# Decayed queries before the memory update on VectorE, memory matmuls before the scores on TensorE

### Which function is being tuned?

```python
for t in range(S):
    kt, vt, qt = (k[:, :, t], v[:, :, t], q[:, :, t])
    m_new = np.maximum(f_gate[:, :, t] + m, i_gate[:, :, t])
    f_stab = np.exp(f_gate[:, :, t] + m - m_new)
    i_stab = np.exp(i_gate[:, :, t] - m_new)
    m = m_new
    C = f_stab[:, :, None, None] * C + i_stab[:, :, None, None] * np.einsum('bhd,bhe->bhde', vt, kt)
    n = f_stab[:, :, None] * n + i_stab[:, :, None] * kt
    h_tilde = np.einsum('bhde,bhe->bhd', C, qt)
    nq = np.einsum('bhd,bhd->bh', n, qt)[:, :, None]
    denom = np.maximum(np.abs(nq), 1.0)
    o = 1.0 / (1.0 + np.exp(-o_gate[:, :, t]))
    y[:, :, t] = o * h_tilde / denom
# then, with x the tokens by 320 columns:
x = (x @ w_a) * (x @ w_b) @ w_out
p = domain_probs / (domain_probs.sum(-1, keepdims=True) + 1e-09)
out = sum(p[:, e:e + 1] * (np.maximum(x @ w1[e], 0.0) @ w2[e]) for e in range(4))
```

### What does the change do?

On TensorE, the memory matmuls `update(n)` move from behind the scores and query exponents of step n + 1 to right behind the own outputs of step n. On VectorE, the decayed queries of step n + 1 are written before the memory of step n in place of after it. The operations, tiles and waits are the same.

```diff
@@ PE, step(n)
                 own_outputs(n)
+                if n < STEPS - 2:
+                    update(n)
                 if more:
                     scores(n + 1)
                     query_exponents(n + 1)
-                if n < STEPS - 2:
-                    update(n)
-                elif more:
+                if more and n >= STEPS - 2:
                     turn_x(0)
-                else:
+                elif not more:
                     turn_x(2)
                     turn_x(3)
@@ DVE, step(n)
                     probabilities(n + 1, 1)
                 else:
                     x_lo(1)
+                if more:
+                    decayed_queries(n + 1)
                 if n < STEPS - 2:
                     update_memory(n)
-                if more:
-                    decayed_queries(n + 1)
```

### What did one profiled run look like?

One profiled execution on the slowest core, in us unless ns is written; L12 is line 12 of the kernel. 1 busy time (PEld: TensorE's weight loads), 2 busy tenths in 40 slices (PEclk: granted clock), 3 DMA queues, 4 the chain that ended last, 5 costly groups with the idle time before them and its releaser, 6 DMA issues.

```text
span 650.0 us, 10112 instructions
## 1 busy us (share of the span) xinstructions
PE 632.6 (97%) x3799; PEld 538.7 (83%) x3799; DVE 218.5 (34%) x408; ACT 166.2 (26%) x338; POOL 191.6 (29%) x182
## 2 busy tenths in 40 slices
PE   6899989999999999999999999999999999999997
PEld 3677768888788888888999898898989898998987
DVE  7345654333622242225132231313222231222222
ACT  7356642322321232223111111111111111111111
POOL 1468837818800000004830018500078000000000
PEclk9579999999999999999999999999999999999999
DMA  8546511302300000001310003200022000001011
GB/s 254 170 131 175 144 51 48 94 26 59 101 19 1 0 1 0 0 0 34 94 52 1 0 0 92 87 0 0 0 59 86 0 0 0 0 0 40 0 40 40
DMA packets 19816, 30.85 MB, mean 47 GB/s; under 512 B 3440, under 2 KB 12656, under 8 KB 19792
## 3 DMA queue, kind: packets, MB, share of 16 engines
q1 hardware_dynamic: 19664, 30.50, 15.9%
q10 hardware_dynamic: 128, 0.03, 0.0%
HBM read 28.43 MB, written 1.97 MB: 47 GB/s over the span
## 4 chain that ended last, share of the span: by engine, by line
PE 93%; DVE 4%; issue 1%; DMA 0%; ACT 0%; SPq 0%; DVEq 0%
PE bank L537 48%; PE bank L622 9%; PE bank L621 9%; PE bank L620 9%; PE bank L579 4%; PE bank L573 4%; PE bank L576 3%; PE bank L403 2%; PE bank L432 2%; PE bank L442 2%; DVE qd L835 1%; DVE mem L843 1%; DVE pr L828 1%; PE bank L513 1%; PE bank L506 0%
## 5 line engine op out<-in xcount | busy, mean ns | idle before, releaser
L537 PE MATMUL bank<-xx,wab 128*128 (+1 forms) x960 | 234.3, 395 | 1.3 <-DVE xx L852 1.3
L537 PEld LDWEIGHTS bank<-xx,wab 128*128 128x128 f32 x960 | 178.8, 188 | 42.5 <-DVE xx L852 1.6
L947 DVE SCALAR_TENSOR_TENSOR act_l<-bank,act_h 128x512 fp32r<-128x512 f32 x96 | 66.3, 691 | 237.2 <-ACT act_h L744 237.1
L744 ACT ACTIVATE act_h<-bank 128x512 fp32r<-128x512 f32 x96 | 57.4, 598 | 282.9 <-PE bank L622 216.5
L297 POOL TENSOR_TENSOR wab<-raw,zeros 128x768 fp32r<-128x768 f32 (+2 forms) x32 | 40.3, 1260 | 187.9 <-PE bank L579 120.9
L537 PE MATMUL bank<-xx,ex 128*128 x384 | 92.7, 391 | 0.0
L537 PEld LDWEIGHTS bank<-xx,ex 128*128 128x128 f32 x384 | 70.9, 188 | 13.4
L907 DVE TENSOR_TENSOR prod<-prod,bank 128x512 f32<-128x512 f32 x36 | 24.7, 686 | 105.0 <-PE bank L537 105.0
L621 PE MATMUL bank<-wab,act_h 128*128 128x320 f32 x192 | 59.4, 309 | 0.0
L622 PE MATMUL bank<-ex,act_l 128*128 128x320 f32 x192 | 59.3, 309 | 0.0
L622 PE MATMUL bank<-wab,act_l 128*128 128x320 f32 x192 | 59.3, 309 | 0.0
(11 more groups left out here) (113 smaller groups left out, 650.4 us busy)
## 6 DMA issues: line engine op xcount, KB each, us to landing
raw<-w SPq DMA_DIRECT2D x16, 320.0 KB, 3.0
raw<-w SPq DMA_DIRECT2D x16, 256.0 KB, 2.6
nat_s<-nat SPq DMA_DIRECT2D x12, 324.0 KB, 4.3
qk_s<-qk SPq DMA_DIRECT2D x24, 160.0 KB
raw<-w SPq DMA_DIRECT2D x16, 128.0 KB, 2.7
tok<-o_gate SPq DMA_DIRECT2D x3, 640.0 KB, 4.8
raw<-w_out SPq DMA_DIRECT2D x6, 320.0 KB, 3.0
raw<-w_a SPq DMA_DIRECT2D x4, 384.0 KB, 3.6
```

The source lines that it names most:

```text
L537: last = nc.tensor.matmul(psum, a, b, start=start and i == 0, stop=stop and i == len(passes) - 1)
L744: nc.scalar.activation(act_h[:, f % 2, :], bank[f % 4][:, :], ACT.Relu).then_inc(hh_ready, 1)
L947: nc.vector.scalar_tensor_tensor(act_l[:, f % 2, :], bank[f % 4][:, :], 0.0, act_h[:, f % 2, :].bitcast(F32), ALU.max, ALU.subtract).then_ ...
```

### How fast was the old version?

| | |
|---|---|
| time before, median of 3 runs | 651.13 us |
| lowest and highest of them | 644.97 and 653.23 us |
| span of the profiled execution, which is its own time | 650.0 us |
| PE busy | 632.6 us (97%) |
| DVE busy | 218.5 us (34%) |
| ACT busy | 166.2 us (26%) |
| POOL busy | 191.6 us (29%) |
| chain that ended last | PE 93%, DVE 4%, issue 1% |

### Did it help?

The kernel now needs 0.6% less time.

The changed kernel takes 647.62 us (median of 20 executions, 642.32 to 650.38) beside 652.03 us for the kernel before (20 executions, 644.97 to 656.72): ratio 0.994, 95% interval 0.992 to 0.996. That is 4.4 us, a small but measured gain. The ratios in this document leave out executions over 1.5% above the fastest of their kernel, so they are not exactly the quotients of the medians beside them. The profiled execution has a span of 645.5 us (650.0 before) at a mean granted clock of 0.991 (0.984 before).

The account below looks back on a forecast made before the run. Prediction: a steady attention step is bound by a TensorE-VectorE ring, the matrix stage untouched. Eight steps give -2.5 us, step 0 +0.7: -1.8 us, about 649.3 us; stated 649.0 us, range 644.5 to 653.0.

Parts of the forecast that it names:

- The ring through TensorE and VectorE bounds a steady step: Attention, 2.4 GHz: carried outputs, own outputs, scores, probability products, memory update and decayed queries release the next carried outputs; net 0.31 us a step.
- The memory update off the ring saves 0.75 us: VectorE, steady attention step: writing the decayed queries first takes the memory update's 0.75 us off the path.
- The memory matmuls on the ring cost 0.44 us: TensorE, steady attention step: memory matmuls, formerly hidden in TensorE's wait, now stand on the path for about 0.44 us.
- At 1.2 GHz the order is free, so eight steps gain, -2.5 us: Attention: at 1.2 GHz TensorE is busy 12.85 of 12.90 us, so no gain; steps 2 to 9 gain, -2.5 us.
- TensorE's own work sets a floor of 5.41 us: Steady attention step: TensorE idles only 0.41 us before the carried outputs, so a step cannot fall below 5.41 us; 5.5 expected.
- Step 0 loses 0.7 us: Step 0 of attention: memory matmuls, 0.71 us at this clock, precede the scores and delay VectorE's ucol copy: +0.7 us.
- The spread of the times is the length of the slow clock: Whole kernel: the earlier runs' spread, 645 to 653 us, was taken to be how long the slow clock lasts.
- The strongest way to the other side: Step 0's longer pause keeps 1.2 GHz one step more, 9.7 us for 5.8: +3.9 us, about 653 us; no separate chance.

### Why was the prediction right, and what it mis-sized?

The forecast was 649.0 us, 1.8 to 2.1 us under the kernel before, within 644.5 to 653.0, and "within 2%" at 0.97. The measured 647.62 us lies inside, and the direction was right; the gain was 4.4 us, about twice the forecast. **The main cause is the shorter step: with the memory update taken off the path that releases the next carried outputs, a steady step takes 5.47 us in place of 5.82.** With the clock held at 2.4 GHz by extra matmuls the two kernels took 645.37 and 642.44 us, a difference of 2.9 us. The rest of the gain, 1.5 us by this pair and about 1.9 us by the clock readings, goes with the clock: 32 executions of the changed kernel had a mean granted clock of 0.9909 and 87 of the kernel before 0.9870, and 0.0038 x 490 us = 1.9 us, 490 us per unit of clock being the slope of time over clock in those 87.

- *The ring through TensorE and VectorE bounds a steady step.* Right for this change. With both orders the step was 5.47 us, with TensorE's order alone 6.13, and in both TensorE waits for VectorE's queries. With VectorE's order alone it was 5.34: there TensorE never waits, and its own work is the limit.
- *The memory update off the ring saves 0.75 us.* It saves 0.66: the decayed queries count 0.70 us when they follow the probabilities, and had counted 0.61 behind the memory update.
- *The memory matmuls on the ring cost 0.44 us.* This was the mis-sized term of the step. They cost 0.31 us: the 0.44 was read behind the query exponents, and behind the own outputs the same sixteen instructions take less of the chain. So a step gains 0.35 us, not 0.31.
- *At 1.2 GHz the order is free, so eight steps gain, -2.5 us.* The first half is right as far as a trace shows it: with VectorE's order alone TensorE was busy 8.00 of 8.00 us from 28 to 36 us at 1.2 GHz. But the slow stretch does not cover step 1 in every execution, and where the clock is back nine steps gain. With the clock held, steps 1 to 9 took 52.39 us before and 49.25 changed, 3.1 us less.
- *TensorE's own work sets a floor of 5.41 us.* This was taken from the old order, as the step less its idle time. The changed kernel's step less its idle 0.34 us is 5.13 us, and VectorE's order alone, in which TensorE never waits, runs at 5.34. The floor depends on the order of the matmuls.
- *Step 0 loses 0.7 us, because the early memory matmuls delay the chain that ends in the copy of ucol, for which the first turn of the outputs waits.* Right. At 2.4 GHz step 0 took 7.81 us in place of 7.49, a loss of 0.3. With those matmuls moved in step 0 alone the kernel before lost 0.7 us at one clock, and with step 0 alone put back the changed kernel won 0.8.
- *The spread of the times is the length of the slow clock.* Right: the kernel before took 645.2 us in its executions at clock 1.000 and 655.7 us, on average, at 0.979. The Trainium skill, "TensorE: Matmul & The Clock Gate", Part 1 on the HAM clock gate, says that the number of matmuls that one kernel runs at the slow clock after its start differs from run to run. Here mean clocks from 0.977 to 1.000 show the same of the slow time that comes later in the kernel.
- *The strongest way to the other side, that the longer pause in step 0 keeps the clock low for longer.* It did not happen. The pause did grow, from 1.46 to 2.36 us, but the slow time was shorter on average: in the profiled executions some 10 us in two stretches, the second of which began in the pause, in place of one of 20. The forecast held the clock only as a risk and put no gain in the sum; at 1.9 us this is the larger part of the miss. That the time still fell inside the range is no merit of the sum on this point: the range was made wide for the spread of the clock, and no reason had been given why the changed kernel should have the better one.

The account at the means, with the nine steps taken at 2.4 GHz: -3.1 us from nine steps, +0.7 us in step 0, -1.9 us from the clock, together -4.3 us; measured 651.51 to 647.11 us, -4.4.

That the clock differs is shown; why it does is open. TensorE's order in steps 1 to 9 alone brought the mean clock to 0.9908, but the changed kernel with only its step 0 put back fell to 0.9883, and twelve executions each do not tell the two readings apart.

The change also left something behind. VectorE's order alone, with the memory matmuls kept where they were, was faster at one clock (640.80 us beside 642.44, both with the extra matmuls). There the memory matmuls run while VectorE makes the probabilities and the queries, and TensorE never waits. Moving them ahead of the scores put them on the ring, and nothing in the step needed them sooner.

### What carries over to other kernels?

When two engines release each other in a ring, put first on each engine what the other one waits for, and keep everything else behind it: here VectorE's half of the change gained 0.48 us a step, and TensorE's half put work on the ring and gave 0.13 us of it back. Price each half alone, and read the cost of a moved instruction in its new neighbourhood, since the same sixteen matmuls cost 0.44 us in one place and 0.31 in the other. When a short kernel's times spread by more than the effect, record the granted clock of every execution and compare at one clock, or fill TensorE's early gaps with throw-away matmuls, which removes most of the spread and gained 5 to 7 us by itself (645.37 us beside 652.27, ratio 0.9917).

### What did the runs show of the hardware that was not expected?

- The clock fell with no long pause ahead of it. In the kernel before TensorE had waited 1.11 and 0.51 us in the last 3 us before the clock went to 1.2 GHz at about 18.6 us; with extra matmuls in those gaps it stayed at 2.4 GHz (1.00 from 16 to 24 us in the profiled execution). The waits, in the kernel before:

```profile
16.80 0.39 PE L388 MATMUL bank<-mask_b,ident_b 128*128 128x512 bf16 x1 [1.11 <-ACT dec L671]
...
17.92 1.35 PE L432 MATMUL bank<-qd,mem 40*41 40x128 f32 x16 [0.51 <-DVE qd L835]
```

- Full occupation did not bring the clock back at once. In the kernel before TensorE was busy 12.85 of 12.90 us from 26.1 to 39.0 us and stayed at 1.2 GHz throughout. In the changed kernel it was at 1.2 GHz from about 19.7 to 23.1 us and again from 26.6 to 33.4, although the pause between the two was longer.
- Ten extra matmuls ahead of the first carried outputs raised the mean clock to 0.9935, eight in the pause of step 0 to 0.9949, and all eighteen to 1.000. The times then lay within 1.7 us (644.57 to 646.28), where the kernel before spreads over 12.
- Slow time cost less than half of itself. A clock of 0.999 in place of 1.000 over 650 us is 1.3 us at 1.2 GHz, and cost 0.49 us. The Trainium skill, "TensorE: Matmul & The Clock Gate", section on oscillation, puts the extra time at half of the slow time, which gives an estimate of 0.65 us here. The measurement is lower. Step 1 of the kernel before took 9.74 us at 1.2 GHz and, with the extra matmuls, 5.82 at 2.4, more than half, and 0.41 of the 5.82 is a wait for VectorE that the slow step did not have.
